# Experts' token tiles shared by two experts: two lanes of 64 gathered rows on two column groups

## The diff under test

A tile is now two lanes of 64 rows, and each lane belongs to an expert of its own (`SUB = 64`). Counts are rounded up to 64 rows; experts are ranked by size and dealt to lanes: ranks 1, 2, 4, 6 to lane 0 and ranks 0, 3, 5, 7 to lane 1. With the counts above lane 0 holds expert 2 (1 tile) and then expert 5 (1 tile), lane 1 holds expert 6 (2 tiles), so there are 2 shared tiles. `entry0` serves lane 0 and `entry1` lane 1.

In `up` the tokens are stationary (64 columns per lane) and 512 columns of `w1` move. The hidden layer comes out with tokens on the partitions, lane 0 on 0 to 63 and lane 1 on 64 to 127, so PE transposes it (`turn_hidden`, 8 transposes per tile) and DVE copies it to `h_T` (`take_hidden`). In `down` the two lanes are column groups too. Excerpt of the diff:

```diff
-        SLOT_COLS = NT + E
+        SUB = P // 2
+        LANE_E = E // 2
+        SLOT_COLS = T // SUB + LANE_E
...
+            link(pool.iota(rank_at[:, :], pattern=[[1, 2], [2, LANE_E]], base=0, channel_multiplier=0,
+                           allow_small_or_imprecise_dtypes=True))
+            pool.memset(rank_at[:, 0:1], 1.0)
+            pool.memset(rank_at[:, LANE_E:LANE_E + 1], 0.0)
+            pool.memset(lane_add[:, 0:LANE_E], 0.0)
+            pool.memset(lane_add[:, LANE_E:E], float(1 << LANE_BIT))
...
+            order(dve.tensor_tensor(grid(pick), by_e(key), of_row(key), ALU.is_gt))
+            order(dve.tensor_reduce(pos_k, grid(pick), AX.X, ALU.add))
+            order(dve.tensor_tensor(grid(pick), by_e(pos_k), of_row(rank_at[:, :]), ALU.is_equal))
...
-                e = sp.value_load(entry_id[0:1, bass.ds(2 * pair + b, 1)], min_val=0, max_val=E - 1)
-
-                done = sp.value_load(meta[0:1, bass.ds(2 * pair + b, 1)], min_val=0, max_val=MAX_TILES)
+                e = sp.value_load(entry_id[0:1, bass.ds(pair + b * LANE_E, 1)], min_val=0, max_val=E - 1)
+
+                done = sp.value_load(meta[0:1, bass.ds(pair + b * LANE_E, 1)], min_val=0, max_val=MAX_TILES)
...
+            def up(s, half):
+
+                cols = slice(half * HALF, (half + 1) * HALF)
+                for c in range(KC):
+                    for lane in range(2):
+                        at = lane * SUB
+                        ins = pe.matmul(htok_ps[at:at + SUB, cols], xg_T[:, c * P + at:c * P + at + SUB],
+                                        w1_sb[lane][:, c, cols], start=(c == 0), stop=(c == KC - 1), skip_group_check=True)
+                ins.then_inc(hid_ready, 1)
+
+            def turn_hidden(s, half):
+
+                pe.wait_ge(hid_out, 2 * s + half + 1)
                 for j in range(4 * half, 4 * half + 4):
...
+                    ins = pe.transpose(hT_ps[:, j * P:(j + 1) * P], h_tok[:, j * P:(j + 1) * P], ident[:, :])
+                ins.then_inc(hid_turned, 1)
...
                 for j in range(4 * half, 4 * half + 4):
...
+                    for lane in range(2):
+                        at = lane * SUB
+                        ins = pe.matmul(y_ps[at:at + SUB, :], h_T[:, j * P + at:j * P + at + SUB],
+                                        w2_sb[lane][:, j, :], start=(j == 0), stop=(j == FC - 1), skip_group_check=True)
...
+            def run_tile(s):
+                need = [pe.value_load(needs[0:1, bass.ds(s + lane * SLOT_COLS, 1)], min_val=16 * WP, max_val=16 * WP * LANE_E)
+                        for lane in range(2)]
+                for lane in range(2):
+                    pe.wait_ge(w1_in[lane], need[lane])
+                pe.wait_ge(xg_out, s + 1)
+                up(s, 0)
+                up(s, 1)
+                turn_hidden(s, 0)
+                turn(s + 1)
+                turn_hidden(s, 1)
+                for lane in range(2):
+                    pe.wait_ge(w2_in[lane], need[lane])
+                pe.wait_ge(y_out, s + 1)
+                down(s, 0)
+                down(s, 1)
...
+            def take_hidden(s, half):
+                dve.wait_ge(hid_turned, 2 * s + half + 1)
+                cols = slice(half * HALF, (half + 1) * HALF)
+                dve.tensor_copy(h_T[:, cols], hT_ps[:, cols]).then_inc(hT_out, 1)
...
+                take_hidden(s, 0)
+                take_hidden(s, 1)
                 stage_gather(s + 2)
                 take_y(s)
                 stage_scatter(s + 1)
```

More of the change, by code:

```diff
@@ L150, in fused_kernel @@
         ld = sb("ld", E * E)
-        key, lead_hot, lead_m8, others, has, pos_k, incl, ent_tiles = (ld[:, 8 * i:8 * i + 8] for i in range(8))
+        key, lead_hot, starts, others, has, pos_k, incl, ent_tiles = (ld[:, 8 * i:8 * i + 8] for i in range(8))
         lead1 = sb("lead1", 8)
-        key_max, id_rev, n_other = (lead1[:, i:i + 1] for i in range(3))
+        key_max, id_rev, n_other, lane0_n, lane1_n, n_tiles = (lead1[:, i:i + 1] for i in range(6))
         lead_id = sb("lead_id", 1, I32)
@@ L157, in fused_kernel @@
         entry_id = sb("entry_id", E, I32)
-        meta = sb("meta", E + 2, I32)
+        meta = sb("meta", E + 1, I32)
+        rank_at = sb("rank_at", E)
+        lane_add = sb("lane_add", E)
         n_entries = sb("n_entries", 2, I32)
@@ L1604, in turn @@
                 ins.then_inc(xg_turned, 1)
-            def up(s, half, b):
-                for j in range(4 * half, 4 * half + 4):
-                    for c in range(KC):
-                        ins = pe.matmul(hT_ps[:, j * P:(j + 1) * P], w1_sb[b][:, c, j * P:(j + 1) * P],
-                                        xg_T[:, c * P:(c + 1) * P], start=(c == 0), stop=(c == KC - 1))
-                ins.then_inc(hid_ready, 1)
-            def down(s, half, b, pair):
-                pe.wait_ge(hid_out, 2 * s + half + 1)
-                if half == 0:
-                    pe.wait_ge(w2_in[b], 16 * WP * (pair + 1))
+            def up(s, half):
[6 more added lines that the diff above has]
+                ins.then_inc(hid_ready, 1)
@@ L1622, in down @@
                 if half == 1:
                     ins.then_inc(y_ready, 1)
-            def run_entry(pair, b):
-                first = pe.value_load(meta[0:1, bass.ds(2 * pair + b + 1, 1)], min_val=0, max_val=MAX_TILES - 1)
-                end = pe.value_load(meta[0:1, bass.ds(2 * pair + b + 2, 1)], min_val=1, max_val=MAX_TILES)
-                pe.wait_ge(w1_in[b], 16 * WP * (pair + 1))
-                pause(pe)
-                with pe.Fori(first, end) as s:
-                    pe.wait_ge(xg_out, s + 1)
-                    up(s, 0, b)
-                    up(s, 1, b)
-                    turn(s + 1)
-                    pe.wait_ge(y_out, s + 1)
-                    down(s, 0, b, pair)
-                    down(s, 1, b, pair)
+            def run_tile(s):
+                need = [pe.value_load(needs[0:1, bass.ds(s + lane * SLOT_COLS, 1)], min_val=16 * WP, max_val=16 * WP * LANE_E)
+                        for lane in range(2)]
+                for lane in range(2):
+                    pe.wait_ge(w1_in[lane], need[lane])
[5 more added lines that the diff above has]
+                turn_hidden(s, 1)
+                for lane in range(2):
+                    pe.wait_ge(w2_in[lane], need[lane])
+                pe.wait_ge(y_out, s + 1)
+                down(s, 0)
+                down(s, 1)
```

106 lines of the change are left out of this document (68 added, 38 removed).

## The program it belongs to

```python
x = attention(q, k, v)                # masks: local, strided
x = (layernorm(h * softmax(h)) * g_ln) @ w_out     # h = x @ w_in
logits = x @ w_gate + modality_bias[modality_id]
e_idx = argmax(logits); gate_w = softmax(logits)[e_idx]
for e in range(E):
    mask = e_idx == e
    h = np.maximum(x[mask] @ w1[e], 0.0)
    out[mask] = gate_w[mask, None] * (h @ w2[e])
```

## The kernel as it stood

| what | value |
|---|---|
| median of 3 runs | 617.23 us (617.22 to 617.24) |
| profiled execution: time, span | 618.93 us, 617.2 us |
| PE busy | 593.7 us, 96% of the span |
| PE on the chain that ended last | 77% |
| DVE, ACT, POOL busy | 309.1, 234.0, 146.2 us |

### Profiler output for the unedited kernel

The page is one execution under the profiler, slowest core; times in us unless marked ns, Lnnn a source line. Parts: engine busy times, 40 slices in busy tenths (PEclk is TensorE's granted clock), DMA queues, the critical chain, the costliest instruction groups (busy, mean ns, idle before and its releaser), DMA issues.

```text
span 617.2 us, 11299 instructions
## 1 busy us (share of the span) xinstructions
PE 593.7 (96%) x3655; PEld 490.5 (79%) x3656; DVE 309.1 (50%) x735; ACT 234.0 (38%) x728; POOL 146.2 (24%) x151
## 2 busy tenths in 40 slices
PE   4899999998999999999999999999999999999995
PEld 3666767677888788888888888997998987788894
DVE  5899999865666666656665613436211200021210
ACT  3788888843333334333434322211221211111210
POOL 5455555541001000242224101010011021101001
PEclk9999999998999999999999999999999999999998
DMA  8966776300000070000000000004910026100000
GB/s 177 188 158 163 172 166 161 90 1 19 17 17 32 20 282 26 18 34 17 17 17 34 18 17 17 16 34 152 395 64 17 32 89 253 35 16 32 15 16 34
DMA packets 69035, 47.47 MB, mean 77 GB/s; under 512 B 54840, under 2 KB 56856, under 8 KB 69008
## 3 DMA queue, kind: packets, MB, share of 16 engines
q1 hardware_dynamic: 66928, 41.08, 23.2%
q0 software_dynamic: 2080, 6.03, 2.8%
HBM read 37.66 MB, written 10.22 MB: 78 GB/s over the span
## 4 chain that ended last, share of the span: by engine, by line
PE 77%; issue 9%; POOL 6%; DVE 3%; SPq 2%; DMA 1%; ACT 1%; POOLq 0%; DVEq 0%; ACTq 0%
PE bank L573 16%; PE pair L971 16%; PE pair L573 15%; PE bank L986 15%; POOL work L545 4%; PE pair L1610 3%; PE pair L1620 3%; PE pair L1079 3%; POOL w_lo L552 2%; PE bank L1099 1%; DMA arena<-in_k 1%; SPq L422 1%; PE pair L1111 1%; PE pair L694 1%; PE bank L705 1%
## 5 line engine op out<-in xcount | busy, mean ns | idle before, releaser
L971 PE MATMUL pair<-x_hi,lead_hi 128*128 128x256 f32 x288 | 82.3, 286 | 0.6 <-DVE lead_h L1031 0.6
L971 PE MATMUL pair<-x_hi,lead_lo 128*128 128x256 f32 x288 | 81.5, 283 | 0.0
L971 PE MATMUL pair<-x_lo,lead_hi 128*128 128x256 f32 x288 | 81.5, 283 | 0.0
L765 ACT ACTIVATE work<-pair,neg_max 96x128 f32<-96x128 f32 (+2 forms) x176 | 61.5, 367 | 18.9 <-PE bank L705 15.3
L1520 POOL TENSOR_TENSOR rstd<-ln_small 128x1 f32 (+1 forms) x18 | 26.4, 1466 | 173.0 <-DVE ln_small L640 173.0
L1042 POOL DMA_INDIRECT out<-work,lead_sidx x18 | 18.0, 1001 | 198.8 <-ACT work L1026 167.6
L573 PE MATMUL pair<-w_hi,x_hi 128*128 128x512 f32 x144 | 58.4, 406 | 0.2 <-ACT arena L754 0.2
L573 PE MATMUL bank<-w_hi,lnT_hi 128*128 128x512 f32 x144 | 57.1, 396 | 1.1 <-DVE lnT_lo L1273 1.1
L545 POOL TENSOR_TENSOR work<-work,row_inv 96x512 f32<-96x512 f32 (+3 forms) x48 | 44.7, 931 | 55.3 <-DVE row_inv L853 55.3
L573 PE MATMUL bank<-w_hi,lnT_lo 128*128 128x512 f32 x144 | 56.7, 394 | 0.0
L573 PE MATMUL bank<-w_lo,lnT_hi 128*128 128x512 f32 x144 | 56.6, 393 | 0.0
(11 more groups left out here) (217 smaller groups left out, 1210.4 us busy)
## 6 DMA issues: line engine op xcount, KB each, us to landing
entry<-in_moe_w SPq DMA_DIRECT2D x12, 1024.0 KB, 13.8
arena<-in_q SPq DMA_DIRECT2D x32, 144.0 KB, 2.9
arena<-in_k SPq DMA_DIRECT2D x32, 144.0 KB, 3.4
x_dram<-work SPq DMA_DIRECT2D x18, 256.0 KB, 2.0
arena<-in_moe_w SPq DMA_DIRECT2D x8, 512.0 KB, 7.7
arena<-in_v SPq DMA_DIRECT2D x16, 144.0 KB, 2.5
work<-in_v SPq DMA_DIRECT2D x16, 135.0 KB
arena<-in_moe_w_in SPq DMA_DIRECT2D x8, 256.0 KB, 3.1
```

Source lines behind the costliest of these rows:

```text
L765: ins = act.activation(probs[g % 2][0:rows, cols], score_ps[g % 2][0:rows, cols], ACT.Exp, bias=neg_max[g % 2][0:rows, n:n + 1], accum_out ...
L971: ins = pe.matmul(lead_h_ps[n % 2][:, jj * BLK:(jj + 1) * BLK], a[:, w], b[:, x], start=(passes == 1), stop=(passes == 3 * KC))
```

## Expected

PE bounds the kernel, busy 96% of the span. Tile stage 32.0 us against 43.65 (-11.65), plus 1.0 at batch 1, gives -10.65: 606.6 us against the median, 608.3 against the profiled execution; range 604.5 to 612.5.

## Measured

Change in run time: -1.3%.

| | before | after |
|---|---|---|
| median of 4 runs each, us | 617.23 (617.0 to 617.24) | 608.96 (607.21 to 611.15) |
| profiled execution, us | 618.93, span 617.2 | 607.21, span 605.4 |

The ratio is 0.9869, with a 95% interval of 0.9836 to 0.9901: faster by 8.3 us, or 1.3%. The forecast was 606.6 us, in a range of 604.5 to 612.5.

A forecast was written before the change was run, and what follows sets the result against it.

The forecast's parts named there:

- The price of a shared tile: PE in the expert tiles: both lanes stream at once, 15.6 us a tile, 31.2 us for two.
- the gate product over four column groups: L1111 in the trace before: eight records took 0.99 us, not 3.43 in turn; basis for the overlapped price.
- (a): Rival in the shared tiles: weight loads not hidden, 19.9 us per tile, 614.4 us in all; chance 0.07.
- (b): Rival in the shared tiles: lanes take turns, 633 us, or both lanes' loads are exposed, 623 us; chance 0.06.
- The waits in tile 1: PE's waits for the third expert's w1 and DVE's hidden copy overlap: 0.8 us together (0 to 2.5).
- the hidden copy: Tile 1: copy queued on DVE behind scatter 0's landing; down can begin 9.2 us after tile 0's end.
- hidden, by little: Third expert's w2: lands some 8.1 us after tile 0's end, needed 8.7 us into tile 1, so no wait.
- DVE's work ahead of batch 1: New numbering and larger batch 1 on DVE: PE waits 1.0 us longer at table batch 1 (0.6 to 1.6).
- Behind the last tile: After the last tile: nothing changes, DVE returns when the last scatter has landed (3.04 us) in both kernels.

The follow-up runs named there:

- one_lane: Changed kernel with lane 0's products left out of up and down; loads, waits and transposes stay: 609.72 us (one run).
- scatter_later: Changed kernel, but DVE copies the hidden layer first and waits for the scatter behind it, first tile peeled off the loop: 606.97 us, ratio 0.9822.
- halves: scatter_later plus a semaphore for each half of w1 and w2, so PE starts on the first half of an expert's weights: 606.49 us, ratio 0.9828.
- rows_dropped: Changed kernel with all row ids of the tiles' scatters set beyond the output, so no row of experts 2, 5 and 6 is written: 608.28 us (one run).
- numbering_later: Changed kernel with DVE building table batch 1 ahead of the numbering of entries, same operations in another order: 605.95 us, ratio 0.9838.
- all_moved: Changed kernel with halves and numbering_later together: 602.47 us, ratio 0.977.
- before_delayed: Kernel before the change with five value-neutral 8-element DVE operations added ahead of batch 1: 619.62 us, ratio 1.0037.
- down_of_eight: Changed kernel, but down has all eight products of lane 0, then all eight of lane 1 (turns of 16 records): 620.15 us (one run).
- turns_of_two: Changed kernel, but the lanes change after every two products (4 records) in place of every one: 608.33 us (one run).

## Afterwards

### Why the prediction was right, and where it was off

**The price of a shared tile: right.** The step rested on one short form, the gate product over four column groups. The forecast was 15.6 us, and 15.58 was measured. Of its terms `up` was taken at 7.00 us (7.02), `down` at 7.00 (7.10), the transposes at 1.32 with 0.25 of waits (1.47 for the three groups, 0.59 + 0.44 + 0.44). Long accumulations, 64 columns and more sets of weights per group change nothing. `one_lane` shows it directly: rivals (a) and (b) fall, the sharing costs no time. What the forecast didn't say is that this holds only for an order in which the lanes change often: in turns of 8 records the same products take 8.9 us, in turns of 16 12.3 us at full clock. Rival (b)'s "in turn", 13.74 us, is not reached, but another loop nest goes most of the way.

The loads of both lanes use the same rows of the array, and ran beside products all the same. The sum that followed from the Trainium skill, "TensorE: Matmul & The Clock Gate", Part 3 (The mechanism), by which a load overlaps only with products of another row group, was 623 us; the trace disagrees with it at 7.08 us for one lane's sixteen records, each with a load of its own. The 2.38x that the same part of that page of the Trainium skill gives for three column tiles, 0.79 of the ideal, had led to some 613 us as an estimate; here two lanes reached 2.0x, all of the ideal (32 records in 7.09 us, 16 in 7.08).

**The waits in tile 1: the mis-sized term.** The forecast was 0.8 us together, and 2.3 were measured. Both mechanisms were named, and `scatter_later` and `halves` show that they are these. For `w1` I took 0.7 us and got 0.48. For the hidden copy I counted that the scatter would land as before, so that DVE would be free of the wait and the staging 8.4 us behind `down`. It was free of both 522.94 - 512.95 = 9.99 us behind it, 1.6 later: from the scatter's start on POOL to DVE's next operation it took 522.23 - 514.72 = 7.51 us, before 521.08 - 514.93 = 6.15, and the staging took 0.7 where I took 0.5. The mis-sized step is that I took the duration from the row of another tile: before, the first tile held expert 2 alone, 9 rows, and all else was dropped by the scatter; the first shared tile holds 73. `rows_dropped` gives back 1.12 of the 1.4 us. That the two waits overlap was right: `down` of tile 1 starts when the copy releases it, 10.83 us behind tile 0's end (forecast 9.2), and a shorter `w1` wait would only have made the wait for the copy longer. The `w2` load, forecast as "hidden, by little", was indeed hidden under the DVE wait and not by itself: 0.65 us of it came out when that wait was gone. The stage's gain was -10.15 us, forecast -11.65.

**DVE's work ahead of batch 1: right in size, but the price was incomplete.** The wait grew by 0.96 us, where 1.0 was forecast. What no step had was the clock behind it, a term put at nothing. Of the ten profiles with a wait of 1.8 to 1.9 us at this place, eight have some 3.4 us at half clock right behind it; of the three with a wait of 0.86 us or none (`before`, `numbering_later`, `all_moved`) none has. `before_delayed` shows it in the kernel before, without any of the change. The two profiles that have the wait and not the stretch (the first of the changed kernel, and `down_of_eight`) say that it isn't certain. Nor does the length of the wait decide it alone: in tile 1 five profiles have a PE wait of 1.7 to 1.8 us for the copy (both of the changed kernel, `one_lane`, `numbering_later`, `turns_of_two`), and the clock stays at 1.00 behind every one of them. The wait of 3.14 us in `down_of_eight` was followed by a stretch 0.9 us later. And a stretch near 140 us, where the change does nothing, stands in seven of the thirteen profiles. Eight of ten against none of three bears out that the longer wait there brings the stretch; what else it takes stays open.

**Behind the last tile: wrong by 0.6 us.** The forecast said that nothing changes there. In the kernel before PE waited 0.62 us for DVE's first `lead_h` of lead block 6, which is queued behind the last scatter; DVE comes back 535.42 - 530.87 = 4.55 us behind the last `down`, in the kernel before 546.99 - 542.05 = 4.94, and the wait is gone. The last tile holds 47 rows of expert 6 and 4 of expert 5 there, before it held 111 rows of expert 6. DVE's earlier return is 0.39 of the 0.62 us. **The kernel before, DVE and PE at this place**:

```profile
546.99 0.15 DVE L1697 COPY s_gate<-slots 128x1 f32 x1 [4.09 <-DMA out<-xT,s_idx]
...
548.40 0.39 PE L971 MATMUL pair<-x_hi,lead_hi 128*128 128x256 f32 x1 [0.62 <-DVE lead_h L1031]
```

That the rows are the reason here too fits `rows_dropped`, where DVE was idle 3.19 us for the last scatter in place of 3.69. It isn't shown: in `before_delayed` the same 111 rows landed in 3.8 us, where they took 3.04 in `before`, and PE waited 1.41 us.

**The total.** Against the median, 606.6 + 1.5 (waits) + 1.7 (clock, in most runs) - 0.6 (tail) = 609.2 us, and 608.96 and 608.5 were measured. Against the profiled span, 606.5 + 1.5 - 0.6 - 2.1 (what lies ahead of the numbering, most of it the stretch at 142.5 us that only the profile of before has) = 605.3, measured 605.4. So the profiled execution came out under the forecast, and the median over it, for reasons that lie at different places. That the profiled span is within 1.1 us of its forecast (605.4 against 606.5) is in part luck: 1.5 us of waits too many and 2.1 us from stretches and start that are none of the change's doing cancel.

**What is open.** Why it is four records that a turn can start ahead of, and whether it is four for products of another shape: all these records have 512 moving columns in fp32. What a stretch of half clock needs besides a wait, as said above.

### What to carry to other kernels

When two small products share TensorE as column groups, send them alternately, product by product, or two by two: the second is then free, while the same products in turns of 8 records took 1.25 times and in turns of 16 records 1.7 times as long. When a merge makes fewer and denser steps, look for what each engine's queue puts in front of the new hand-over: here the copy that PE needs stood behind a wait for a scatter that nobody needed yet, and putting it first, with table batch 1 ahead of the numbering and a semaphore for each half of the weights, gave 5.5 us more (8.9 us under the kernel before, then 14.4, each on its own chip). A wait of under 2 us on PE, an engine that is otherwise hardly ever idle, can cost about twice its length, through the clock behind it; it did so at table batch 1, and not in tile 1. And a duration read from one tile belongs to what that tile held: count the rows before carrying it over.

### What the runs showed of the hardware

- Products of one column group with 64 stationary columns and 512 moving ones in fp32 run at 0.429 us a record, with a new weight load for each and all rows in use; a second column group beside it costs 0.01 us in 7.
- The length of a turn sets the overlap of two column groups: turns of 2, 4, 8 and 16 records gave 7.1, 7.1, 8.9 and 12.3 us for 32 records at full clock. In turns of 8 and 16 a turn starts beside the last four records of the other group's turn, ahead of three that stand before it in the program.
- Behind a PE wait of 1.8 us between full stretches the granted clock fell from 1.00 to 0.50 for 3.41 us, in eight of ten profiles, at a price of 1.6 us; behind 0.86 us it stayed at 1.00 in the one profile that has such a wait. At another place, in tile 1, it stayed at 1.00 behind waits of 1.7 to 1.8 us in five of five.
- The indirect scatter of 128 rows of 2 KB, two loads of 1 MB beside it, landed 7.37 us after its issue with 73 rows written (6.9 to 7.4 in ten profiles) and 6.25 with none: dropping all rows doesn't make it free, and writing 73 costs 1.1 us more. The last scatter, with no load beside it, took 2.6 us with 51 rows and 2.1 with none; with 111 rows it took 3.04 and 3.8 in two profiles.
